# Local and block attention, two expert layers: the probabilities of two heads turned as three blocks of 128, the block means summed on GpSimd first

**Profiler page.** The page is one execution under the profiler, slowest core; times in us unless marked ns, Lnnn a source line. Parts: engine busy times, 40 slices in busy tenths (PEclk is TensorE's granted clock), DMA queues, the critical chain, the costliest instruction groups (busy, mean ns, idle before and its releaser), DMA issues.

```text
span 693.3 us, 11440 instructions
## 1 busy us (share of the span) xinstructions
PE 660.6 (95%) x3329; PEld 551.9 (80%) x3330; DVE 285.0 (41%) x780; ACT 219.7 (32%) x504; POOL 68.9 (10%) x81
## 2 busy tenths in 40 slices
PE   5999999999889599999999999999999999999993
PEld 3888888889868488888888788888888888888882
DVE  2665555544487312542214565532432222322221
ACT  2554545442245321442214443321211111111111
POOL 2200000001235300020000010000300002000002
PEclk9999999998569799999999999999999999999997
DMA  7532333101476911541011553320100001000001
GB/s 174 116 86 71 89 90 87 45 17 61 168 274 184 187 55 45 170 148 45 30 45 47 171 162 107 91 77 6 70 17 1 0 1 44 17 0 0 0 0 61
DMA packets 73100, 53.01 MB, mean 76 GB/s; under 512 B 46816, under 2 KB 59376, under 8 KB 73072
## 3 DMA queue, kind: packets, MB, share of 16 engines
q1 hardware_dynamic: 65760, 36.38, 20.0%
q10 hardware_dynamic: 4320, 7.87, 3.5%
q0 software_dynamic: 2992, 8.42, 3.2%
HBM read 40.57 MB, written 12.07 MB: 76 GB/s over the span
## 4 chain that ended last, share of the span: by engine, by line
PE 90%; DMA 3%; DVE 3%; issue 1%; POOL 1%; ACT 0%; ACTq 0%; DVEq 0%; SPq 0%
PE ps L760 9%; PE ps L762 9%; PE ps L761 9%; PE ps L569 5%; PE ps L541 5%; PE ps L778 5%; PE ps L776 5%; PE ps L777 5%; PE ps L568 4%; PE ps L696 3%; PE ps L698 3%; PE ps L697 3%; PE ps L669 3%; PE ps L671 3%; PE ps L670 3%; PE ps L526 2%
## 5 line engine op out<-in xcount | busy, mean ns | idle before, releaser
L760 PE MATMUL ps<-x2T,wm 128*128 (+1 forms) x288 | 112.1, 389 | 0.5 <-issue 0.5
L762 PE MATMUL ps<-x2T,wm 128*128 (+1 forms) x288 | 112.1, 389 | 0.0
L761 PE MATMUL ps<-x2T,wm 128*128 (+1 forms) x288 | 112.0, 389 | 0.0
L1424 DVE TENSOR_TENSOR sg<-sg,ps 128x512 f32<-128x512 f32 x36 | 24.7, 687 | 99.4 <-ACT sg L1008 96.5
L760 PEld LDWEIGHTS ps<-x2T,wm 128*128 128x128 f32 x288 | 54.1, 188 | 12.0 <-issue 0.9
L762 PEld LDWEIGHTS ps<-x2T,wm 128*128 128x128 f32 x288 | 54.1, 188 | 11.3
L761 PEld LDWEIGHTS ps<-x2T,wm 128*128 128x128 f32 x288 | 54.1, 188 | 11.2
L776 PE MATMUL ps<-wm,h2T 128*128 128x512 f32 x144 | 56.8, 394 | 0.0
L778 PE MATMUL ps<-wm,h2T 128*128 128x512 f32 x144 | 56.2, 390 | 0.0
L777 PE MATMUL ps<-wm,h2T 128*128 128x512 f32 x144 | 56.1, 389 | 0.0
L1008 ACT ACTIVATE sg<-ps 128x512 f32<-128x512 f32 x36 | 21.5, 598 | 100.0 <-PE ps L762 100.0
(11 more groups left out here) (182 smaller groups left out, 1080.3 us busy)
## 6 DMA issues: line engine op xcount, KB each, us to landing
raw<-in_moe_w_dram SPq DMA_DIRECT2D x24, 512.0 KB, 5.6
xin<-x_in_slots ACTq DMA_DIRECT2D x16, 256.0 KB, 2.7
y_sorted<-ysb ACTq DMA_DIRECT2D x14, 256.0 KB, 2.1
qn<-in_q_dram SPq DMA_DIRECT2D x16, 192.0 KB, 2.9
kn<-in_k_dram SPq DMA_DIRECT2D x16, 192.0 KB, 3.1
v<-in_v_dram SPq DMA_DIRECT2D x48, 64.0 KB, 2.0
raw<-in_moe_w_gate_dram SPq DMA_DIRECT2D x12, 256.0 KB, 3.0
raw<-in_moe_w_val_dram SPq DMA_DIRECT2D x12, 256.0 KB, 3.2
```

The lines of the kernel that those rows point to most:

```text
L760: mm(o, hi, xh, start=(kk == 0), stop=False)
L761: mm(o, hi, xl, start=False, stop=False)
L762: last = mm(o, lo, xh, start=False, stop=(kk == KD - 1))
```

**Old kernel.**

| | before |
|---|---|
| median of 3 runs | 699.44 us (lowest 696.98, highest 1279.12) |
| the profiled execution, span | 693.3 us |
| TensorE busy | 660.6 us (95%), 3329 instructions |
| VectorE busy | 285.0 us (41%) |
| ScalarE busy | 219.7 us (32%) |
| GpSimd busy | 68.9 us (10%) |
| share of the last chain on TensorE | 90% |
| HBM read, written | 40.57 MB, 12.07 MB |

**Reference program.**

```python
k_sum = k.reshape(B, H, nb, block, D).max(axis=3)
v_sum = v.reshape(B, H, nb, block, D).mean(axis=3)
scores_l = scale * np.matmul(q, k.transpose(0, 1, 3, 2))
mask_l = np.abs(pos[:, None] - pos[None, :]) < window
scores_s = scale * np.einsum('bhsd,bhnd->bhsn', q, k_sum) + np.log(block)
scores_all = np.concatenate([np.where(mask_l, scores_l, -1e9), scores_s], axis=-1)
a = np.exp(scores_all - np.max(scores_all, axis=-1, keepdims=True))
a = a / (np.sum(a, axis=-1, keepdims=True) + 1e-09)
return np.matmul(a, np.concatenate([v, v_sum], axis=2))
```

**Change tried.**

- The probabilities of two heads stand side by side, each padded with zeros to 192 columns, which makes three blocks of 128: the first 128 columns of head 0; its last 64 beside the first 64 of head 1; the last 128 of head 1. So 3 transposes and one copy (on ScalarE, 128x384) take the place of 4 transposes and two copies.
- The product with v is three matmuls of 128 rows: the middle block against 128 columns with a block-diagonal piece of v, the outer ones against 64 columns each. The tile vw holds the four pieces; zeros are written into it once.
- The block means: GpSimd sums 8 rows of v into one in three additions (96 partial sums a unit), from a second load of v (vm), and one matmul of 96 rows makes the means from them, in place of seven over v1 and v2. They are computed one unit ahead. GpSimd spreads them into vw.

```diff
+PADC = 192
+SUB = 4
+PARTS = NB * SUB
+MEAN_A, MEAN_B = 32, 96
...
-    done = 0
-    for t in range(TQ + 1):
-        first, rows = (KEY0[t], P) if t < TQ else (KEY0[-1] + P, KEYS - P)
-        for r in range(rows):
-            if first + r >= done:
-                att[r, A_MEAN + t * P + 2 * WINDOW + (first + r) // BLOCK] = 1.0 / BLOCK
-        done = first + rows
+    for r in range(PARTS):
+        for first in (MEAN_A, MEAN_B):
+            att[r, A_MEAN + first + r // SUB] = 1.0 / BLOCK
...
-        pr, at = place("pr", at, [P, 3, 2, COLS], F32)
+        pr, at = place("pr", at, [P, 3, 2, PADC], F32)
...
-        pT1, at = place("pT1", at, [P, 2, 2, P], F32)
-        pT2, at = place("pT2", at, [COLS - P, 2, 2, P], F32)
+        pT, at = place("pT", at, [P, 2, 3 * P], F32)
...
-        v1, at = place("v1", at, [P, 2, TQ, 2 * D], F32)
-        v2, at = place("v2", at, [KEYS - P + NB, 2, TQ, 2 * D], F32)
-        vsum, at = place("vsum", at, [KEYS - P + NB, 2 * D], F32)
+        vw, at = place("vw", at, [P, 2, TQ, 4 * D], F32)
+        vm, at = place("vm", at, [PARTS, 2, 2, BLOCK // SUB * D], F32)
+        vsum, at = place("vsum", at, [P, 2, 2 * D], F32)
...
-        vmean = ps[:, 1, 2 * P:2 * P + 2 * D]
+        vmean = [ps[:, 1, 2 * P:3 * P], ps[:, 1, 3 * P:4 * P]]
...
             def load_v(unit, s):
                 wait(sp, pv_done, TQ * (unit - 1))
-                for t in range(TQ):
-                    src = v_v[unit]
-                    sp.dma_start(v1[:, s, t, :].rearrange("p (h d) -> p h d", h=2), src[KEY0[t]:KEY0[t] + P]).then_inc(v_in[s], 16)
-                    sp.dma_start(v2[0:KEYS - P, s, t, :].rearrange("p (h d) -> p h d", h=2),
-                                 src[KEY0[t] + P:KEY0[t] + KEYS]).then_inc(v_in[s], 16)
+                src = v_v[unit]
+
+                def piece(cols, rows, hh, first):
+                    n = rows.stop - rows.start
+                    for t in (0, TQ - 1):
+                        sp.dma_start(vw[rows, s, t, cols], src[KEY0[t] + first:KEY0[t] + first + n, hh]).then_inc(v_in[s], 16)
+                    span = src[KEY0[1] + first:KEY0[1] + first + (TQ - 2) * P, hh].rearrange("(t p) d -> p t d", p=P)
+                    sp.dma_start(vw[rows, s, 1:TQ - 1, cols], span[0:n]).then_inc(v_in[s], 16)
+
+                piece(slice(0, D), slice(0, P), 0, 0)
+                piece(slice(D, 2 * D), slice(0, KEYS - P), 0, P)
+                piece(slice(2 * D, 3 * D), slice(D, P), 1, 0)
+                piece(slice(3 * D, 4 * D), slice(0, KEYS - D), 1, D)
+
+            def load_vm(unit, s):
+                wait(sp, means_done, unit - 1)
+                for hh in range(2):
+                    sp.dma_start(vm[:, s, hh, :], v_v[unit][:, hh].rearrange("(p k) d -> p (k d)", p=PARTS)).then_inc(vm_in[s], 16)
 
             load_q(0)
             sp.dma_start(ident[:], t_ident).then_inc(ident_in, 16)
             load_k(0)
             sp.dma_start(att[:], t_att).then_inc(att_in, 16)
+            load_vm(0, 0)
             load_q(1)
             load_v(0, 0)
             load_k(1)
+            load_vm(1, 1)
             sp.dma_start(tab[:], t_small).then_inc(small_in, 16)
             sp.dma_start(wg[:], w_gate.rearrange("(k p) e -> p k e", p=P)).then_inc(small_in, 16)
             sp.dma_start(mb[:], modality_bias.partition_broadcast(P)).then_inc(small_in, 16)
@@ -333,9 +348,11 @@
             with sp.Fori(1, NSTEP // TQ // 2) as pair:
                 load_q(2 * pair)
                 load_k(2 * pair)
+                load_vm(2 * pair, 0)
                 load_v(2 * pair - 1, 1)
                 load_q(2 * pair + 1)
                 load_k(2 * pair + 1)
+                load_vm(2 * pair + 1, 1)
                 load_v(2 * pair, 0)
             load_v(NSTEP // TQ - 1, 1)
...
+            nc.gpsimd.memset(pr[:, :, :, COLS:PADC], 0.0).then_inc(zero_filled, 1)
+            pool.wait_ge(zero_filled, 3)
+
+            def sum_parts(unit, s):
+                pool.wait_ge(vm_in[s], 32 * (unit // 2 + 1))
+                w = BLOCK // SUB * D
+                for k in range(3):
+                    w //= 2
+                    ins = nc.gpsimd.tensor_tensor(vm[:, s, :, 0:w], vm[:, s, :, 0:w], vm[:, s, :, w:2 * w], ALU.add)
+                    if k < 2:
+                        ins.then_inc(vm_step, 1)
+                        pool.wait_ge(vm_step, 2 * unit + k + 1)
+                    else:
+                        ins.then_inc(vm_summed, 1)
+                pool.wait_ge(vm_summed, unit + 1)
+
+            def spread_means(unit, s):
+                pool.wait_ge(means_copied, unit + 1)
+                wait(pool, pv_done, TQ * (unit - 1))
+                for n, (first, col) in enumerate(((MEAN_A, D), (MEAN_B, 3 * D))):
+                    rows = slice(first, first + NB)
+                    nc.gpsimd.tensor_copy(vw[rows, s, :, col:col + D],
+                                          vsum[rows, s, n * D:(n + 1) * D].unsqueeze(1).broadcast_to([NB, TQ, D])).then_inc(means_spread, 1)
+                    pool.wait_ge(means_spread, 2 * unit + n + 1)
+
+            sum_parts(0, 0)
+            for n, (rows, col) in enumerate(((slice(0, D), 2 * D), (slice(D, P), D), (slice(32, D), D), (slice(MEAN_B, P), 3 * D))):
+                nc.gpsimd.memset(vw[rows, :, :, col:col + D], 0.0).then_inc(zero_filled, 1)
+                pool.wait_ge(zero_filled, 4 + n)
+            sum_parts(1, 1)
             nc.gpsimd.memset(zeros[:], 0.0).then_inc(zero_filled, 1)
-
-
-            def spread_means(unit):
-                rows = slice(KEYS - P, KEYS - P + NB)
-                pool.wait_ge(means_copied, unit + 1)
-                slot = unit % 2 if isinstance(unit, int) else unit & 1
-                v2_unit = v2[rows, bass.ds(slot, 1)].rearrange("p a t c -> p (a t) c")
-                nc.gpsimd.tensor_copy(v2_unit, vsum[rows].unsqueeze(1).broadcast_to([NB, TQ, 2 * D])).then_inc(means_spread, 1)
-
-            pool.wait_ge(zero_filled, 3)
-            spread_means(0)
-
-
+            pool.wait_ge(zero_filled, 8)
+            spread_means(0, 0)
+            spread_means(1, 1)
...
-            with pool.Fori(1, B * H // 2) as unit:
-                spread_means(unit)
-                pool.dma_start(xs[bass.ds(unit * ROOM, P), :], zeros[:]).then_inc(pads_zeroed, 16)
+            pool.dma_start(xs[ROOM:ROOM + P, :], zeros[:]).then_inc(pads_zeroed, 16)
+            for unit in range(2, B * H // 2):
+                sum_parts(unit, unit % 2)
+                pool.dma_start(xs[unit * ROOM:unit * ROOM + P, :], zeros[:]).then_inc(pads_zeroed, 16)
+                spread_means(unit, unit % 2)
...
-                wait(pe, means_copied, unit)
+                if not (isinstance(unit, int) and unit == 0):
+                    pe.wait_ge(means_copied, unit + 1)
                 for t in range(TQ):
                     last = pe.transpose(turned[:, t * P:(t + 1) * P], kn[:, t].rearrange("p h d -> p (h d)"), ident[:])
                 last.then_inc(k_turned, 1)
 
 
             def block_means(unit, s):
-                u2 = unit // 2 if isinstance(unit, int) else unit >> 1
-                pe.wait_ge(v_in[s], 16 * 2 * TQ * (u2 + 1))
-                if not (isinstance(unit, int) and unit == NSTEP // TQ - 1):
-                    pe.wait_ge(q_copied, 2 * (unit + 2))
-                for t in range(TQ + 1):
-                    lhsT, rhs = att[:, A_MEAN + t * P:A_MEAN + (t + 1) * P], v1[:, s, t % TQ, :]
-                    if t == TQ:
-                        lhsT, rhs = lhsT[0:KEYS - P], v2[0:KEYS - P, s, TQ - 1, :]
-                    last = mm(vmean, lhsT, rhs, start=(t == 0), stop=(t == TQ))
-                last.then_inc(means_done, 1)
+                pe.wait_ge(vm_summed, unit + 1)
+                mm(vmean[s], att[0:PARTS, A_MEAN:A_MEAN + P], vm[:, s, :, 0:D], start=True, stop=True).then_inc(means_done, 1)
 
             def step(n, at):
                 t, unit = n % TQ, 2 * at + n // TQ
@@ -546,31 +578,36 @@
                 if n >= 2 and not (static and n - 2 >= NSTEP):
                     c = count - 2
                     pe.wait_ge(probs_ready, 2 * (c + 1))
-                    wait(pe, pT1_copied, c)
-                    wait(pe, pT2_copied, c)
-                    for hh in range(2):
-                        pe.transpose(ps[:, 4, hh * P:(hh + 1) * P], pr[:, (n - 2) % 3, hh, 0:P], ident[:])
-                    for hh in range(2):
-                        last = pe.transpose(ps[0:COLS - P, 5, hh * P:(hh + 1) * P],
-                                            pr[:, (n - 2) % 3, hh, P:COLS], ident[:])
+                    wait(pe, pT_copied, c - 1)
+                    flat = pr[:, (n - 2) % 3].rearrange("p h c -> p (h c)")
+                    for k in range(3):
+                        last = pe.transpose(ps[:, 4 + n % 2, k * P:(k + 1) * P], flat[:, k * P:(k + 1) * P], ident[:])
                     last.then_inc(probs_turned, 1)
 
                 if n >= 3:
                     c, r = count - 3, n - 3
```

(62 more changed lines are left out.)

**Outcome.** The edit saved 6.6% of the run time.

The changed kernel takes 649.47 us (median of 4 runs, 648.82 to 652.21) against 698.21 for the kernel before: the ratio is 0.9343, with a 95% interval of 0.9318 to 0.9367. That is 48.7 us less, where 30 were forecast. One execution of before, of 1279.12 us, was disturbed: it is left out of the ratio, and without it the median of before is 696.98 and the difference 47.5 us. The profiled execution has a span of 647.0 us, 46.3 less than before.

What follows compares the result with a forecast made beforehand. TensorE was taken to bound the attention: 4.4 to 5.4 us saved of 18.80 a unit, 35 to 43 over eight units; 39 less 9 for start, q waits and later loads gives some 30, so 669 us, range 657 to 683.

Steps and rivals of the forecast that it cites:

- That TensorE bounds the attention, so that its work comes off the end: Attention: TensorE is always busy from 80 to 100 us, so work removed shortens the time until another engine binds.
- The product with v: Each attention step: three matmuls take 0.84 to 1.01 us in place of 1.35 for four.
- Transposes, 0.46 to 0.35 us a step: Each attention step: three transposes should take 0.35 us where four take 0.46.
- Block means, 1.67 us saved in a unit: Block means of each unit: seven matmuls fall to one, from 1.95 us, saving 1.67 us.
- Start, 4 us given back: Start of the kernel: waiting for two units' rows of v and GpSimd's sums costs about 4 us.
- Wait for q at the block means, 0.4 us a unit: Second step of a unit: TensorE reaches the means before VectorE has copied q, some 0.4 us, 3 us in all.
- ScalarE's slack: Attention: ScalarE's copy grows from 366 ns to about 0.47 us but, waiting 69.8 us for transposes, stays off the path.
- Some 2 us lost behind the attention: After the attention: routing and expert weight loads shift with its end, save 2 us or so.
- The way to the other side, GpSimd late for every unit: Every unit's means: late GpSimd sums and copies make TensorE wait 4 to 5 us, its clock falls, 705 us; slower: 0.03.

**Why the prediction was too cautious.**

**The main cause of the outcome** is that the change makes every matmul with v use the whole height of TensorE's array. Before, matmuls of 128 and of 56 rows alternated, four changes a step, and each change cost about 0.14 us, four of them 0.57 of a step of 2.61 us. With nothing done but padding the 56 rows with zeros to 128, the old kernel fell from 695.14 to 668.49 us, 26.7 of the 48.7 us that the whole change brings. With the same four matmuls in an order that has two changes a step it fell to 681.96, half of that. The block means as one matmul, with the sums of 8 rows done by GpSimd, bring 13.1 us alone (682.05). The rest is one transpose and one matmul fewer in a step, less what the start gives back.

**That TensorE bounds the attention, so that its work comes off the end: right.** It was busy for all of the middle before and for 19.47 of 20 us after. The padding alone took 0.57 us off each of 48 steps, 27.4 us, and 26.7 off the time; the block means alone 1.63 us off each of eight units, 13.0, and 13.1 off the time.

**The product with v, forecast at 0.84 to 1.01 us a step after the change: the step that failed.** It takes 0.62 us. The estimate multiplied a price per matmul by three: 0.34 us, a quarter of the old product, as the most, and 0.28 us, a seventh of the block means' 1.95, as the least. Both prices held changes of row count, and the term had no place for them. The old product's 1.35 us for four are 0.84 for the matmuls (measured with equal rows) and the rest for changes. The seven matmuls of the block means stand behind one of 56 rows and end with one of 32. In their middle, where all have 128 rows, the passes begin 0.11 us after one another (eleven starts from 89.57 to 90.69 us in the trace of before), 0.22 a matmul and 1.57 for seven. The other 0.38 us are lost at the changes, into 128 rows, to 32 and back. So a lower bound was taken from a row that was itself not free of the effect, and was read for 128 columns while two of the three matmuls have 64. The saving of the product is 0.73 us a step, not 0.34 to 0.51: over 48 steps 35 us in place of 16 to 24, between 11 and 19 us more than forecast, where the whole forecast fell short by some 19. The trace of before could have told:

```profile
88.27 0.43 PE L569 MATMUL ps<-v,pT 56*128 56x64 f32 x2
88.63 0.43 PE L568 MATMUL ps<-v,pT 128*128 128x64 f32 x2
89.00 0.43 PE L569 MATMUL ps<-v,pT 56*128 56x64 f32 x2
```

The first matmul of this product began at 88.01, behind a transpose of 128 rows, and was followed after 0.26 us. Each later one stands behind one of the other height and was followed after 0.36, whether it had 128 rows or 56.

**Transposes, 0.46 to 0.35 us a step: right** (0.35). **Block means, 1.67 us saved in a unit: right** (1.95 to 0.32, and 13.1 us with that part alone).

**Start, 4 us given back: too low.** The scores of step 4 start 8.0 us later. TensorE waits 6.4 us for GpSimd's sums of the second unit, whose rows of v are loaded behind the first unit's v and k. In a kernel with the padding and the new block means, but these for the unit at hand, the scores of step 2 came 6.5 us earlier. The mechanism was named, the size was off. A part of the 8 us is the pace: in each trace TensorE's first instructions take almost twice the time of the same ones later. Before, that ended at 13.8 us. In the changed kernel it had ended too when the first block means came (16.7 us), but TensorE then stood idle from 17.1 to 23.5 us, the granted clock was 0.50 from 20 to 28, half of its full speed, and from the scores of step 2 to those of step 3 it took 3.30 us in place of 1.91. Where it ends also changes from execution to execution. The block means of the first unit, the same fourteen passes, in the trace of before and in that of the other order of the matmuls, which changes nothing before them:

```profile
15.59 1.99 PE L526 MATMUL ps<-v,att 128*128 128x128 f32 x14 [1.15 <-DVE qT L1045]
...
16.15 3.62 PE L526 MATMUL ps<-v,att 128*128 128x128 f32 x14 [1.15 <-DVE qT L1046]
```

The scores of step 4 came 3.9 us later there than in the trace of before. The windows give a granted clock of 1.00 for this stretch (16 to 20 us) in both, so at the start of a program the pace is read from the lengths of equal instructions and not from that column.

**Wait for q at the block means, 0.4 us a unit: right.** It is 0.26 to 0.61 us in six units, 2.1 us in sum.

**ScalarE's slack: right**, but less of it is left than the sentence sounded. Its copy takes 475 ns as forecast, and it is now busy 16.93 of 20 us; by these two numbers (an estimate) a further cut of TensorE's work by some 13% would meet it.

**Some 2 us lost behind the attention: wrong in sign.** From the first rank computation of the expert layer to the second the changed kernel takes 15.7 us, the old one 22.4, and 0.9 are lost behind it. Most of this difference goes with TensorE's clock, for which the sum had no term; the last part tells of it.

**The way to the other side, GpSimd late for every unit: did not happen.** Between 30 and 130 us no wait of TensorE names GpSimd; the three additions of a unit take 2.5 us (19.6 us over eight units) of a period of 12.19.

**What to carry to other kernels.**

Before pricing a fp32 matmul from a trace, sort its rows by the height of their operands and look at the pitch from start to start where the height changes: here a change between 56 and 128 rows cost 0.14 us, and a stream of small matmuls of one height (64 columns) ran at 0.17 to 0.22 us each. Pad a short operand with zeros where it stands between full ones (27 us here for three memsets at the start), or order the matmuls so that equal heights are neighbours (13 us here); at 96 rows and at 120 nothing was lost beside 128, so nothing would be gained by padding those. And work that is moved one unit ahead has its first instance on the path at the start: 6.5 us here.

**What the runs showed of the hardware that was not expected.**

The length of a weight load does not tell of the cost. Before, the loads of 56 rows lasted 183 to 186 ns and those of 128 rows 189, yet matmuls that changed the height were 0.36 us apart and others 0.17 to 0.26. That the load's time goes by columns and not by rows is also what the Trainium skill says in "TensorE: Matmul & The Clock Gate", section Step-by-step: what each phase is for; the trace agrees (184 against 189 ns for 128 columns, and 107 for 56 columns), but whoever takes from it that rows do not matter misses the price of the change. The number of weight columns has no such price: the two transposes of 56 columns and the two of 128 take 0.46 us together in before, and four of 128 columns take 0.45 in the run with the padding.

What does tell is when the load begins. A matmul behind one of the same height, in the run with the padding, and one behind another height, in before (PEld is the weight load):

```profile
84.58 0.30 PEld L576 LDWEIGHTS ps<-v,pT 128*128 128x128 f32 x2
84.63 0.39 PE L576 MATMUL ps<-v,pT 128*128 128x64 f32 x2
...
93.18 0.30 PEld L568 LDWEIGHTS ps<-v,pT 128*128 128x128 f32 x2
93.18 0.43 PE L568 MATMUL ps<-v,pT 128*128 128x64 f32 x2
```

Among equal heights the load starts 0.05 us ahead of its matmul, and passes follow every 0.11 us. At a change both start together, 0.20 us behind the last pass of the other height, and the second pass follows 0.16 us later: 0.09 and 0.05 us more, the 0.14 of a change.

TensorE's clock has a part in the 46.3 us between the two traces; how much of it is in the medians is not shown. In the stretch behind the attention it falls to half (from 2.4 to 1.2 GHz) in both kernels, but at another point of the program. The windows of before:

```profile
164.00:167.00 3.00, 3.00 (x28) 2.86 (x26) 1.67 (x7) 0.71 (x2) 0.00 (x0) 1.00 0.00 0
167.00:170.00 3.00, 3.00 (x21) 2.82 (x21) 2.52 (x16) 0.59 (x1) 0.00 (x0) 0.57 0.10 20
170.00:173.00 3.00, 3.00 (x15) 3.00 (x16) 0.57 (x2) 0.00 (x0) 2.13 (x3) 0.50 0.94 324
```

and of after:

```profile
132.00:134.00 2.00, 2.00 (x21) 2.00 (x20) 1.12 (x2) 1.15 (x2) 1.39 (x3) 1.00 0.97 326
134.00:136.00 2.00, 1.58 (x12) 1.42 (x11) 1.05 (x2) 0.00 (x0) 1.70 (x2) 0.74 0.96 348
136.00:139.00 3.00, 2.90 (x16) 2.81 (x14) 1.58 (x4) 2.48 (x3) 1.89 (x2) 0.50 0.83 332
```

Before, the clock fell at the first rank computation (167.4 us), while TensorE was busy for the whole of its windows; after, two groups of gate matmuls later (135.0 us). The same sixteen passes of the gate take 3.42 us at the half clock and 1.85 at the full one. The stretch between the two rank computations took 22.4 us before, 22.3 with the new block means alone, 17.9 with the other order, 16.1 with the padding and 15.7 in the changed kernel. It holds two products with v, which in the changed kernel are 1.5 us shorter at the full clock; the rest of the difference, some 5 us, goes with the clock. How much of it stays in the time is less plain: with the padding alone 4.7 us were lost again behind the stretch, in the changed kernel 0.9.

When the clock falls is not set by the change alone. In the trace of the changed kernel with the third matmul over 96 rows, whose steps are as long as those over 128, it fell at the first rank computation too (126.3 us):

```profile
126.26 1.95 PE L637 MATMUL ps<-ident,xnat 128*128 128x128 f32 x8
128.01 3.42 PE L649 MATMUL ps<-wg,gxT 128*128 128x8 f32 x16
```

The stretch took 19.9 us there, 4.3 more than with 128 rows, and the time from the first rank computation to the end 522.7 us in place of 519.9. So in this one pair of traces an earlier fall cost 2.8 us at the end, while the medians of the two kernels are 0.2 us apart. What makes the clock fall early or late was not tried and stays open.
